# Two top-k mixtures after a convolution: TensorE's loops, the weight splits and the final store rewritten

## The edit

TensorE runs one loop over all slots of a mixture and no longer reads each expert's first slot and count; its waits for the weights go, and it waits for x_hl's low half (xl_ready) before the first matmul of a slot. split_w1_l and split_w2_l each treat two pairs in one instruction, so that they act at every second pair: w1 at pairs 1 and 3, w2 ahead of pairs 0 and 2. In mixture 2 the fetch of so_far and VectorE's add go; the store adds in the DMA to out, which gains 256 rows behind the last token that padding entries write to. In mixture 1 a part of one slot gets a body of its own.

```diff
+            def zero_beyond():
+                sp_.dma_start(out[N:N + SLOT].rearrange("(p r) d -> p (r d)", r=SUBS), zeros[:]).then_inc(beyond_zeroed, 16)
...
             def split_w1_l(g, p):
-                dve.wait_ge(w1h_ready, PAIRS * g + p + 1)
-                f = slice(2 * p * P, (2 * p + 2) * P)
-                V.tensor_tensor(w1ml[:, f], raw1m[:, f], w1mh[:, f], ALU.subtract)
-                V.tensor_tensor(w1s[DL:P, f], raw1l[DL:P, f], w1s[DL:P, f], ALU.subtract).then_inc(w1_ready, 1)
+                if p % 2:
+                    dve.wait_ge(w1h_ready, PAIRS * g + p + 1)
+                    f = slice((2 * p - 2) * P, (2 * p + 2) * P)
+                    V.tensor_tensor(w1ml[:, f], raw1m[:, f], w1mh[:, f], ALU.subtract)
+                    V.tensor_tensor(w1s[DL:P, f], raw1l[DL:P, f], w1s[DL:P, f], ALU.subtract).then_inc(w1_ready, 2)
 
             def split_w2_l(g, p):
-                dve.wait_ge(w2h_ready, PAIRS * g + p + 1)
-                c = slice(2 * p, 2 * p + 2)
-                V.tensor_tensor(w2hl[:, c, WY:WY + D], raw2[:, c, :], w2hl[:, c, 0:D], ALU.subtract).then_inc(w2_ready, 1)
+                if p % 2 == 0:
+                    dve.wait_ge(w2h_ready, PAIRS * g + p + 2)
+                    c = slice(2 * p, 2 * p + 4)
+                    V.tensor_tensor(w2hl[:, c, WY:WY + D], raw2[:, c, :], w2hl[:, c, 0:D], ALU.subtract).then_inc(w2_ready, 2)
...
                         last = V.scalar_tensor_tensor(y[:, a, 0:width], bank[5 + a][:, 0:width], weight, y_b[:, a, 0:width], ALU.mult, ALU.add)
-                    if m == 0:
-                        last.then_inc(y_ready[m], 1)
-                    else:
-                        link(last)
-                        dve.wait_ge(so_far_in, 16 * SUBS * s + 16 * SUBS)
-                        V.tensor_tensor(y[:, :, 0:D], y[:, :, 0:D], so_far[:], ALU.add).then_inc(y_ready[m], 1)
+                    last.then_inc(y_ready[m], 1)
...
-                        body(start, e, True, False)
                         with dve.If(more > 0):
+                            body(start, e, True, False)
                             with dve.If(more > 1):
                                 with dve.Fori(1, more) as j:
                                     body(start + j, e, False, False)
                             body(start + more, e, False, True)
                         with dve.Else():
-                            note_late()
-                            for p in range(PAIRS):
-                                split_w1_l(e + 1, p)
+                            body(start, e, True, True)
...
-                def layer1(s, e, p):
+                def layer1(s, p):
                     if p == 0:
-                        pe.wait_ge(xh_ready[m], s + 1)
-                    pe.wait_ge(w1_ready, PAIRS * (PART0[m] + e) + p + 1)
+                        pe.wait_ge(xl_ready[m], s + 1)
...
-                        if (p, i) == (0, 0):
-                            pe.wait_ge(xl_ready[m], s + 1)
...
-                    pe.wait_ge(w2_ready, PAIRS * (PART0[m] + e) + p + 1)
                     pe.wait_ge(hl_ready[m], PAIRS * s + p + 1)
...
-                start, more = slots_of(pe, m, 0)
-                second_half(0, 0)
-                with pe.If(more > 0):
-                    with pe.Fori(1, more + 1) as j:
-                        body(j, 0)
-                with pe.Fori(1, PARTS[m]) as e:
-                    start, more = slots_of(pe, m, e)
-                    with pe.Fori(0, more + 1) as j:
-                        body(start + j, e)
+                second_half(0)
+                with pe.Fori(1, total) as s:
+                    for p in range(PAIRS):
+                        layer1(s, p)
+                    second_half(s)
...
-            def fetch_so_far(s):
-                ...
             def take_tokens(s):
-                until((out_stored, 16 * SUBS * s))
+                until((out_stored, 16 * SUBS * s), (at_ready, s + 1))
...
                     G.indirect_dma_start(out, bass.IndirectOffsetOnAxis(at_c[:, a:a + 1], axis=0), y[:, a, 0:D], None,
-                                         bounds_check=N - 1, oob_is_err=False).then_inc(out_stored, 16)
+                                         bounds_check=N + SLOT - 1, oob_is_err=True, compute_op=ALU.add).then_inc(out_stored, 16)
...
                 with pool.Fori(0, more + 1) as j:
-                    fetch_so_far(start + j)
                     take_tokens(start + j)
                     next_tokens(start + j + 1)
                     store_out(start + j)
```

More of the change, by code:

```diff
@@ L43 @@
 PAIRS = F // (2 * P)
-NOWHERE = float(1 << 20)
 NO_EXPERT = float(1 << 15)
@@ L213, in attention_and_two_mixtures @@
         pause = sb("pause", [P, P])
-        so_far = sb("so_far", [P, SUBS, D])
+        beyond_i = sb("beyond_i", [P, SUBS], i32)
         tok_n = sb("tok_n", [P, SUBS])
@@ L259, in attention_and_two_mixtures @@
         dve_m = two("dve_m")
-        out_zeroed, so_far_in, out_stored, at_ready, at_taken = sem("out_zeroed"), sem("so_far_in"), sem("out_stored"), sem("at_ready"), sem("at_taken")
+        out_zeroed, beyond_zeroed, out_stored, at_ready, at_taken = sem("out_zeroed"), sem("beyond_zeroed"), sem("out_stored"), sem("at_ready"), sem("at_taken")
+        beyond_known = sem("beyond_known")
         block = ctx.enter_context(nc.Block())
@@ L296, in zero_out @@
             def zero_out(part):
-                dst = out.rearrange("(c p r) d -> c p (r d)", p=P, r=SUBS)[bass.ds(part, 1)]
+                dst = out[0:N].rearrange("(c p r) d -> c p (r d)", p=P, r=SUBS)[bass.ds(part, 1)]
                 sp_.dma_start(dst.rearrange("o p w -> (o p) w"), zeros[:]).then_inc(out_zeroed, 16)
+            def zero_beyond():
+                sp_.dma_start(out[N:N + SLOT].rearrange("(p r) d -> p (r d)", r=SUBS), zeros[:]).then_inc(beyond_zeroed, 16)
             def load_turned(e):
@@ L328, in _ @@
                                   pad_rows[:]).then_inc(first_padded[m], 16)
+            zero_beyond()
             for c in range(XIN, CHUNKS):
@@ L880, in _, with finish_y @@
                 width = WY if m == 0 else D
-                def finish_y(s, link):
+                def finish_y(s):
                     dve.wait_ge(yb_ready[m], s + 1)
@@ L959, in note_late @@
                     V.tensor_scalar(late[:], bank[7][0:1, 0:1], float(EARLY_ROWS[1] * SLOT), None, ALU.is_lt).then_inc(late_ready, 1)
-                STEPS = [10, 1][m]
+                STEPS = [10, 0][m]
                 def body(s, e, first, last):
@@ L991, in body @@
                             note_late()
-                    finish_y(s, link)
+                    finish_y(s)
                     if m == 1:
@@ L1199, in _, with layer2 @@
                 width = WY if m == 0 else D
-                def layer2(s, e, p):
+                def layer2(s, p):
                     if p == 0:
                         pe.wait_ge(y_ready[m], s)
-                    pe.wait_ge(w2_ready, PAIRS * (PART0[m] + e) + p + 1)
                     pe.wait_ge(hl_ready[m], PAIRS * s + p + 1)
@@ L1222, in second_ranks, with second_half @@
                     T.matmul(dst, ones_b[:], count2[:].rearrange("p a e -> p (a e)"), start=False, stop=True).then_inc(r_rank_done, 1)
-                def body(s, e):
+                def second_half(s):
                     for p in range(PAIRS):
[L1226 to L1231, removed]
+                        layer2(s, p)
                         if m == 0 and p == 2:
@@ L1235, in _ @@
                 for p in range(PAIRS):
-                    layer1(0, 0, p)
+                    layer1(0, p)
                 pe.wait_ge(tables_ready[m], 1)
                 total = total_of(pe, m)
-                start, more = slots_of(pe, m, 0)
-                second_half(0, 0)
-                with pe.If(more > 0):
-                    with pe.Fori(1, more + 1) as j:
-                        body(j, 0)
-                with pe.Fori(1, PARTS[m]) as e:
-                    start, more = slots_of(pe, m, e)
-                    with pe.Fori(0, more + 1) as j:
-                        body(start + j, e)
+                second_half(0)
[3 more added lines that the diff above has]
+                    second_half(s)
                 if m == 0:
@@ L1281, in _ @@
             G.memset(pad_rows[:, :, 0:TOKEN], 0.0)
-            G.memset(pad_rows[:, :, TOKEN:TOKEN + 1], NOWHERE)
-            G.memset(so_far[:], 0.0)
+            G.iota(beyond_i[:], [[P, SUBS]], base=N, channel_multiplier=1).then_inc(beyond_known, 1)
+            pool.wait_ge(beyond_known, 1)
+            G.tensor_copy(pad_rows[:, :, TOKEN], beyond_i[:])
             G.memset(sent_mark[:], 0.0).then_inc(row_free, RING - 2)
@@ L1352, in next_tokens @@
                     (captured[1], s + 1),
-                    (so_far_in, 16 * SUBS * s),
                     (at_taken, s),
@@ L1378, in store_out @@
```

(8 more changed lines are left out.)

## The program it belongs to

```python
# 1. causal convolution of 7 taps, softmaxed weights, 8 heads of 24 channels
x = conv(x, softmax(weight))                 # 4 x 3584 x 192 -> N x 192
# 2. mixture 1: one of 8 experts for each token (F = 1024)
logits = x @ w_gate; e = argmax(logits); g = softmax(logits)[e]
x = g * (relu(x @ w1[e]) @ w2[e])
# 3. mixture 2: two of 8 experts for each token, noisy gate
noisy = x @ w_gate + log1p(exp(x @ w_noise)) * noise
top2, w = two largest of noisy, softmax over the two
out[t] = sum over k of w[t, k] * (relu(x[t] @ w1[top2[t, k]]) @ w2[top2[t, k]])
```

## Baseline

| what | value |
|---|---|
| time, median of 3 | 1916.32 us |
| the profiled execution: its own time, its span | 1917.41 us, 1915.4 us |
| mean granted TensorE clock | 0.983 |
| busy share of the span: TensorE, VectorE, ScalarE, GpSimd | 96%, 71%, 46%, 51% |
| chain that ended last, by engine | TensorE 76%, VectorE 11%, issue 6%, DMA and its queue 4% |
| L897, y + so_far, 128x384, VectorE, 116 times | 0.56 us each |
| L697 and L698, w1 subtractions of 256 columns | 0.42 us each |
| L703, w2 subtraction of 384 columns | 0.56 us each |
| L866, a subtraction of 128x512 into the same type | 0.69 us each |
| L1365, fetch of so_far, GpSimd, 232 times | 1.06 us each |

### Its profile

One profiled execution on the slowest core, in us unless ns is written; L12 is line 12 of the kernel. 1 busy time (PEld: TensorE's weight loads), 2 busy tenths in 40 slices (PEclk: granted clock), 3 DMA queues, 4 the chain that ended last, 5 costly groups with the idle time before them and its releaser, 6 DMA issues.

```text
span 1915.4 us, 52160 instructions
## 1 busy us (share of the span) xinstructions
PE 1835.5 (96%) x13552; PEld 1773.6 (93%) x13553; DVE 1350.7 (71%) x3970; ACT 875.5 (46%) x1948; POOL 973.2 (51%) x1471
## 2 busy tenths in 40 slices
PE   8978999999999999699999999999999999999998
PEld 6658999999998999699999999999999999999997
DVE  5777888888888888766666666666666666666665
ACT  5554555555555555344444444443443434434434
POOL 4888655544444444444444454444444444444544
PEclk9989999999999999899999999999999999999999
DMA  8635544534444344533433433433433433434332
GB/s 283 228 114 148 131 124 114 136 95 123 106 103 122 92 119 92 135 87 72 91 85 72 93 82 72 111 72 71 110 72 71 105 72 76 105 71 93 87 73 53
DMA packets 492098, 199.10 MB, mean 104 GB/s; under 512 B 445587, under 2 KB 466265, under 8 KB 489767
## 3 DMA queue, kind: packets, MB, share of 16 engines
q1 hardware_dynamic: 451991, 118.36, 29.4%
q0 software_dynamic: 39936, 79.95, 13.4%
q10 hardware_dynamic: 144, 0.49, 0.1%
HBM read 124.91 MB, written 77.88 MB: 106 GB/s over the span
## 4 chain that ended last, share of the span: by engine, by line
PE 76%; DVE 11%; issue 6%; SPq 2%; DMA 2%; ACT 1%; DVEq 1%; ACTq 0%; POOL 0%; POOLq 0%
PE bank L1211 25%; PE bank L1212 11%; PE bank L1190 7%; PE bank L1196 7%; PE bank L1195 7%; PE bank L1191 7%; PE bank L1192 7%; DVE h_l L901 2%; DVE turned L861 2%; PE bank L1061 2%; DVE w1hs L698 1%; PE bank L1137 1%; DVE w1ml L697 1%; SPq L350 1%; DVE w2hl L703 1%
## 5 line engine op out<-in xcount | busy, mean ns | idle before, releaser
L1211 PE MATMUL bank<-w2hl,h_h 128*128 128x384 f32 (+1 forms) x2832 | 854.9, 366 | 24.5 <-DVE h_l L901 24.2
L1212 PE MATMUL bank<-w2hl,h_l 128*128 128x192 f32 (+1 forms) x2832 | 722.7, 255 | 0.0
L596 ACT ACTIVATE h_h<-bank 128x512 fp32r<-128x512 f32 x708 | 422.7, 597 | 317.0 <-PE bank L1196 307.2
L1211 PEld LDWEIGHTS bank<-w2hl,h_h 128*128 128x128 f32 x2832 | 534.4, 189 | 35.7 <-DVE h_l L901 29.3
L1212 PEld LDWEIGHTS bank<-w2hl,h_l 128*128 128x128 f32 x2832 | 543.6, 192 | 0.0
L901 DVE SCALAR_TENSOR_TENSOR h_l<-bank,h_h 128x512 fp32r<-128x512 f32 x708 | 477.0, 687 | 60.3 <-issue 22.5
L1190 PE MATMUL bank<-x_hl,w1hs 128*128 128x256 f32 x1416 | 407.5, 288 | 15.4 <-ACT x_hl L574 10.3
L1195 PE MATMUL bank<-x_hl,w1hs 128*128 128x256 f32 x1416 | 403.0, 285 | 0.0
L1196 PE MATMUL bank<-x_hl,w1hs 128*128 128x256 f32 x1416 | 402.7, 284 | 0.0
L1191 PE MATMUL bank<-x_hl,w1ml 128*128 128x256 f32 x1416 | 401.9, 284 | 0.0
L1192 PE MATMUL bank<-x_hl,w1hs 128*128 128x256 f32 x1416 | 400.9, 283 | 0.0
(11 more groups left out here) (200 smaller groups left out, 1682.6 us busy)
## 6 DMA issues: line engine op xcount, KB each, us to landing
blocks<-rows_of_mixture SPq DMA_DIRECT2D x716, 64.0 KB
raw<-in_w_of_both SPq DMA_DIRECT2D x18, 1024.0 KB, 5.4
raw<-in_w_of_both SPq DMA_DIRECT2D x18, 768.0 KB, 4.6
out<-zeros SPq DMA_DIRECT2D x61, 192.0 KB
x_in<-in_x SPq DMA_DIRECT2D x15, 768.0 KB, 5.8
raw<-in_moe_w_turned SPq DMA_DIRECT2D x8, 768.0 KB
rows_of_mixture<-pad_rows SPq DMA_DIRECT2D x22, 208.0 KB, 2.1
rows_of_mixture<-x_in,pos POOLq DMA_INDIRECT x248
```

The costliest lines, as they stand in the source:

```text
L596: nc.scalar.activation(h_h[:, 2 * p:2 * p + 2, :].rearrange("p c t -> p (c t)"), bank[1 + p][:], ACT.Relu).then_inc(hh_ready[m], 1)
L1211: T.matmul(dst, h_h[:, c, tok], both, start=(c == 0), stop=False)
L1212: last = T.matmul(bank[5 + a][:, 0:width], h_l[:, c, tok], w2hl[:, c, 0:width], start=False, stop=(c == F // P - 1))
```

## Forecast, written ahead of the run

TensorE was taken to bound both mixtures except at expert changes, where VectorE's splits delay it. About 12 us, about 7 us, 0 to 2 us and nothing for the fetch were summed as 18 us less: 1898 us, range 1887 to 1911.

## Timing with the edit

The kernel now needs 1.1% less time.

The changed kernel takes 1896.23 us (median of 4 runs, 1894.0 to 1897.12) against 1916.82 us before in the same runs: 20.6 us less, ratio 0.989 with a 95% interval of 0.9873 to 0.9907. The profiled execution took 1897.12 us, its span is 1895.4 us, the mean granted TensorE clock 0.987.

What follows compares the result with a forecast made beforehand.

Steps and rivals of the forecast that it cites:

- The place of the gain: Last and first slot of each expert: VectorE splits weights between the h_l subtractions TensorE waits for; 2.66 us over in mixture 2.
- Mixture 2: At its eight expert changes: 1.5 us of the 2.66 us per change saved, about 12 us in all.
- the last half of the w1 splits: Last slot of an expert: this half moves behind the fourth h_l, so TensorE resumes sooner; no separate size given.
- the fetch of so_far: Mixture 2: it leaves GpSimd, which already idles before each store; gain nothing.
- Mixture 1: At its eight expert changes: 0.9 us per change saved, about 7 us in all.
- The way to the other side: Mixture 2: adding store landing 8 us later lengthens 116 slots by 2 us, about 2130 us; slower 0.11.
- TensorE's loops: Register reads and outer loop leaving TensorE lie mostly under VectorE's longer slot: 0 to 2 us.

## Review

### Why the prediction was right, and where its sizes were off

The main cause: at the changes of experts VectorE, not TensorE, sets the length of a slot. There it splits weights, in the last slot of one expert and the first of the next, and the change takes work out of these two slots or moves it behind what TensorE waits for. Of the 20.0 us between the two traced spans, 15.6 us lie between the first and the last y (a slot's output) of mixture 2 and 5.4 us in mixture 1, while the end grew. In mixture 2 TensorE's second layer nearly stops waiting for h_l, the low half that VectorE makes of ReLU's output (us in total, times, longest; first before, then after):

```profile
PE bank L1211 <- DVE h_l L901: 12.1, 17, 1.8
```

```profile
PE bank L1211 <- DVE h_l L905: 0.6, 1, 0.6
```

In mixture 1 this wait does not fall (12.1 and 14.2 us); there the lengths of the slots show the gain. Both parts of the change do it: the adding store alone brought the kernel to 1906.1 us, the splits in half as many instructions (with TensorE's loop) alone to 1902.85 us, both to 1896.23 us. The gains of 10.7 and 14.7 us overlap by some 5 us, because in mixture 2 both shorten the same slots: the eight last slots lose 0.72 us each by the store alone, 1.03 us by the splits and loop alone, and 1.03 us by both, since they are then as long as plain ones.

- **The place of the gain was right.** The forecast put it into the last and the first slot of each expert. In mixture 2 these went from 10.39 and 10.97 us to 9.40 and 10.15 us; plain slots stayed at 9.35 us, although VectorE does 0.56 us less in each.
- **Mixture 2 was under-sized.** 1.5 us per change and 12 us in all were forecast; the slots show 1.85 us (1.03 in the last, 0.82 in the first), and the mixture 15.6 us. Two steps were too small. The forecast let the last half of the w1 splits move behind the fourth h_l, so that TensorE resumes sooner, but gave no time for it: with the splits moved and nothing else changed, the last slots went from 10.38 to 9.45 us. And it put the fetch of so_far (what the tokens' rows hold) at nothing because GpSimd idles. GpSimd had time, but VectorE's add waited for the fetched data, 8.3 us in the kernel before. Most of that was hidden there; it made three last slots longer, by 1.3 us together. Once the splits were merged and the plain store kept, the add waited 17.3 us. Putting only VectorE's add back (zeros, no fetch) cost mixture 2 4.7 us of the 9.4 us that the whole plain store cost it; the other 4.7 us are the fetch's.
- **Mixture 1 came out a little small.** 0.9 us per change, 7 us in all, were forecast; the last slot gained 0.41 us (12.58 to 12.17), the first about 0.3 us, the mixture 5.4 us in this trace. In two other traces with the same code for mixture 1 it gained 7.3 and 8.5 us, so only the sizes per slot are clearly below the forecast. VectorE is busy through nearly the whole last slot there, so little more than the fixed part of the removed instructions is won: 256 columns take 0.42 us and 512 take 0.68 us, so a merged pair saves 0.16 us. Moving the splits without merging them made these last slots longer, 13.17 us, and took the kernel to 1914.8 us only. The Trainium skill, "VectorE: DVE Perf Modes", section "The TRN2 errata", gives (N + 151) / 0.96 ns for an fp32 tensor_tensor add of N columns. By that page the subtractions here would take 424 and 691 ns, an estimate; the rows, 0.42 and 0.68 to 0.69 us, agree.
- **The end was left out of the sum.** The last store now adds in the DMA: from the last y to the end it takes 10.0 us instead of 7.7 us, 2.3 us lost. The last two issues of the store, timeline of GpSimd, first before, then after:

```profile
1910.08 1.02 POOL L1378 DMA_INDIRECT out<-y,at_c  x1 [2.90 <-DVE y L897]
1911.40 0.99 POOL L1378 DMA_INDIRECT out<-y,at_c  x1 [0.30 <-issue]
```

```profile
1887.03 1.56 POOL L1359 DMA_INDIRECT out<-y,at_c  x1 [2.25 <-DVE y L900]
1888.89 1.55 POOL L1359 DMA_INDIRECT out<-y,at_c  x1 [0.30 <-issue]
```

  The two take 3.4 us (1887.03 to 1890.44) where two plain ones took 2.3 us, and 4.9 us pass from there to the end of the span where 3.0 us did. This is paid once; inside the mixture it is hidden.
- **The way to the other side was not taken.** The forecast said that the kernel would end slower if the store landed 8 us later, and counted some 6 us of slack. The adding store lands 3.5 us after its issue (median), which leaves 2.3 us (median) before the next y: enough, but not 6 us. One y was held by a store, in a slot where the second issue had come 2.65 us late: VectorE idled 0.97 us before it, against 0.91 to 0.94 us before the y of other last slots.
- **TensorE's loops** were sized at 0 to 2 us. With them back the kernel took 1898.9 us (1895.5 to 1900.5), not told apart from 1894.0 to 1897.1 us without.

That the total came out 2 us beside the forecast is in part luck. The terms as written (12, 7 and 0 to 2 us) add up to 19 to 21 us, and not to the 18 us from which 1898 us was taken. Between the two traces mixture 2 gave 3.6 us more than its term, mixture 1 1.6 us less, and the end, which had no term, cost 2.3 us; these errors nearly cancel.

### What to carry to other kernels

Where one engine bounds the plain slots and another the slots at a change, look at the slots at the change one by one: 0.56 us of VectorE's time in each of 116 slots cost 0.6 us in 7 of them and next to nothing in the others. Where work is moved to matters as much as how much of it there is: the w1 splits moved behind the h_l that TensorE waits for took 0.93 us out of a last slot of mixture 2 without a single instruction less. An idle issuing engine does not make its transfer free; see whether the reader of the data waits for it. Before a loop body is copied for a special case, count the loop's instructions and look for loads of instructions in each pass: with the adding store and unmerged splits the kernel took 1906.1 us without the new body for parts of one slot (and with TensorE's old loops) and 1959.1 us with it, although that body never ran; with the splits merged the kernel has the body and does not lose that time.

### What the runs showed of the hardware

- An indirect store of 128 rows of 192 fp32 that adds to DRAM holds GpSimd 1.57 us per issue against 1.01 us for a plain one, and the span ended 4.9 us after the end of the last issue in place of 3.0 us. Inside mixture 2 it lands 3.5 us after its issue (median of 232).
- VectorE's loop over experts in mixture 1 stood still about 6.6 us more per pass (first slot about 18.0 us against 11.36 us with the same splits) when its program, as built, had 920 instructions; with 891 or fewer it did not. The instruction queue's packets went from 18 to 58.
